# Loading and splitting two large weights in twelve small pieces inside a recurrence

### What does this kernel compute?

```
# 1. recurrence: r, k, v, w are [4, 8, 768, 48]; per head a 48x48 state
for t in range(S):
    y[t]  = r[t] @ (state + (u * k[t]) outer v[t])
    state = w[t][:, None] * state + k[t] outer v[t]
# 2. x = y as [4, 768, 384]; four attention experts, top 2 by logits x @ w_gate
for e in range(4):
    a = softmax(causal(scale * (x @ wq[e]) @ (x @ wk[e]).T))
    out += gate[e] * (a @ (x @ wv[e])) @ wo[e]
# 3. feed-forward: w_ch1 [384, 1536], w_ch2 [1536, 384]
xn = (x - mean) / sqrt(var + 1e-6) * g_ln
return x + relu(xn @ w_ch1) @ w_ch2
```

### Which lines change?

w_ch1 is loaded in nine pieces of 128x512 (262 KB), one in each of turns 1 to 9, w_ch2 in twelve pieces of 128x384 (197 KB), one in each of turns 1 to 12. They are issued after the turn's other loads and its store of y, just ahead of the small store of sums. ScalarE makes w_ch1's high pieces in turns 3 to 11 and w_ch2's in turns 2 to 13. GpSimd makes w_ch2's low pieces in turns 3 to 14, and w_ch1's after the recurrence as before. wq and wk (786 KB) move to turn 10, wv and w_gate (about 400 KB) to turn 12. wo (393 KB) moves to turn 13; it lands where its own low part will be, and no longer in the staging buffer. VectorE's low parts of the expert weights keep their place.

```diff
+        wo_home = ExitStack()
+        wo_raw = sb("wo_raw", [P, EP, DM], on=wo_home)
+        wo_home.close()
         wo_lo = sb("wo_lo", [P, EP, DM], F32R)
...
-            EXPERTS_AT = 3, 7
+            W1_AT, W2_AT, EXPERTS_AT = 1, 1, (10, 12, 13)
+
+            def load_weights(un):
+                n = un - W1_AT
+                if 0 <= n < W1_PIECES:
+                    t, part = divmod(n, CUTS)
+                    sp.dma_start(w1_piece(n)[0], w_ch1[t * P:(t + 1) * P, part * CUT:(part + 1) * CUT]
+                                 ).then_inc(w1_in[n % 4], 16)
+                n = un - W2_AT
+                if 0 <= n < FT:
+                    sp.dma_start(w2_piece(n)[0], w_ch2[n * P:(n + 1) * P, :]).then_inc(w2_in[n % 4], 16)
+                if un in EXPERTS_AT:
+                    load_expert(EXPERTS_AT.index(un))
 
             def turn(un, b, i):
                 load_sums(un, i)
-                if inner(un) and i == 1:
-                    sp.dma_start(w1_raw[:, b, :], w_ch1[bass.ds(b * P, P), :]).then_inc(raw_in[0], 16)
-                if un in EXPERTS_AT:
-                    load_expert(EXPERTS_AT.index(un))
...
                     store_y(un - 1, b, i - 1)
+                load_weights(un)
                 if exists(un + 1):
                     store_sums(un + 1, i + 1)
 
             turns(sp, turn)
-            load_expert(2)
-            sp.wait_ge(x_first, 16)
-            sp.dma_start(w2_raw[:, :, :], w_ch2.rearrange("(t p) n -> p t n", p=P)).then_inc(raw_in[1], 16)
...
+            def w2_low(n):
+
+                here, hi, lo = w2_piece(n)
+                pool.wait_ge(w2_split, n + 1)
+                pool.tensor_tensor(lo, here, hi.bitcast(F32), ALU.subtract).then_inc(w2_rest, 1)
+
+            W2_LOW_AT = 3
...
                     triangles(un, i, 1)
+                if 0 <= un - W2_LOW_AT < FT:
+                    w2_low(un - W2_LOW_AT)
...
                     pool.tensor_tensor(rstd[:, par], vare[:, par], power[:, :], ALU.pow).then_inc(rstd_ok, 1)
-                    if b == 0 and slot in LOW_AT:
-                        for n in LOW_AT[slot]:
-                            low(1, *divmod(n, CUTS))
...
-            RAW_HIGH_1, HIGH_AT = 4, 2
+            W1_HIGH_AT, W2_HIGH_AT = 3, 2
...
-                if RAW_HIGH_1 <= un < RAW_HIGH_1 + IN_LOOP:
-                    raw_high(0, *divmod(un - RAW_HIGH_1, CUTS))
+                if 0 <= un - W1_HIGH_AT < W1_PIECES:
+                    w1_high(un - W1_HIGH_AT)
+                if 0 <= un - W2_HIGH_AT < FT:
+                    w2_high(un - W2_HIGH_AT)
...
-                    if b == 0 and HIGH_AT <= rd < HIGH_AT + IN_LOOP:
-                        raw_high(1, *divmod(rd - HIGH_AT, CUTS))
...
                 if b == 0:
-                    pe.wait_ge(raw_lo[0], IN_LOOP)
+                    pe.wait_ge(w1_rest, W1_PIECES)
+                    pe.wait_ge(w2_rest, FT)
...
-                    if b == 0 and m == 0:
-                        pe.wait_ge(raw_lo[1], IN_LOOP)
```

More of the change, by code:

```diff
@@ L202, in build @@
         small_in = sem("small_in")
-        stage_in = [sem("stage_in0"), sem("stage_in1")]
+        stage_in = [sem("stage_in0"), sem("stage_in1"), sem("stage_in2")]
         stage_hi = sem("stage_hi")
@@ L214, in build @@
         khn_ok = sem("khn_ok")
[L215 to L218, removed]
+        w1_in = [sem(f"w1_in{j}") for j in range(4)]
+        w1_split = sem("w1_split")
+        w1_scaled = sem("w1_scaled")
+        w1_rest = sem("w1_rest")
+        w2_in = [sem(f"w2_in{j}") for j in range(4)]
+        w2_split = sem("w2_split")
+        w2_rest = sem("w2_rest")
         suf_ok = sem("suf_ok")
@@ L300, in build, with w1_piece, w2_piece @@
         assert KT == B - 1 and FG * KT == FT and FG * DM == F and CUT * CUTS == F
[L301 to L307, removed]
+        W1_PIECES = KT * CUTS
+        def w1_piece(n):
+            t, part = divmod(n, CUTS)
+            return [x[:, t, part * CUT:(part + 1) * CUT] for x in (w1_raw, w1_hi, w1_lo)]
+        def w2_piece(n):
+            return [x[:, n, :] for x in (w2_raw, w2_hi, w2_lo)]
         def expert_piece(n):
             hi, lo = ((wqk_hi, wqk_lo), (wvg_hi, wvg_lo), (wo_hi, wo_lo))[n]
-            t, c = (KT, KT, EP)[n], (2 * QW, VW, DM)[n]
+            if n == 2:
+                return wo_raw[:, :, :], hi[:, :, :], lo[:, :, :]
+            t, c = KT, (2 * QW, VW)[n]
             return stage[:, n % 2, 0:t * c].rearrange("p (t n) -> p t n", n=c), hi[:, :, :], lo[:, :, :]
@@ L329, in expert_loads @@
             return [(st, wo.rearrange("(a e) d n -> (e d) a n", a=EP))]
-        def landed(n):
-            return sum(len(expert_loads(m)) for m in range(n % 2, n + 1, 2))
         PREP = 3
@@ L523, in load_expert @@
             def load_expert(n):
-                if n == 2:
-                    sp.wait_ge(stage_lo, 1)
                 for dst, src in expert_loads(n):
-                    sp.dma_start(dst, src).then_inc(stage_in[n % 2], 16)
-            EXPERTS_AT = 3, 7
+                    sp.dma_start(dst, src).then_inc(stage_in[n], 16)
+            W1_AT, W2_AT, EXPERTS_AT = 1, 1, (10, 12, 13)
+            def load_weights(un):
+                n = un - W1_AT
+                if 0 <= n < W1_PIECES:
+                    t, part = divmod(n, CUTS)
+                    sp.dma_start(w1_piece(n)[0], w_ch1[t * P:(t + 1) * P, part * CUT:(part + 1) * CUT]
[5 more added lines that the diff above has]
+                    load_expert(EXPERTS_AT.index(un))
             def turn(un, b, i):
                 load_sums(un, i)
-                if inner(un) and i == 1:
-                    sp.dma_start(w1_raw[:, b, :], w_ch1[bass.ds(b * P, P), :]).then_inc(raw_in[0], 16)
-                if un in EXPERTS_AT:
-                    load_expert(EXPERTS_AT.index(un))
                 if exists(un + 3):
@@ L634, in triangles, with w1_low @@
                                    pattern=[[0, GC * 2], [1, HALF]], channel_multiplier=-1).then_inc(tri_ok, 1)
[L636 to L644, removed]
+            def w1_low(n):
+                here, hi, lo = w1_piece(n)
+                t = n // CUTS
+                pool.wait_ge(w1_split, n + 1)
+                pool.tensor_tensor(here, here, gain[:, t:t + 1].to_broadcast([P, CUT]), ALU.mult).then_inc(w1_scaled, 1)
+                pool.wait_ge(w1_scaled, n + 1)
+                pool.tensor_tensor(lo, here, hi.bitcast(F32), ALU.subtract).then_inc(w1_rest, 1)
+            def w2_low(n):
[3 more added lines that the diff above has]
+            W2_LOW_AT = 3
+            assert W2_LOW_AT + FT < NU
             pool.wait_ge(small_in, 32)
@@ L730, in by_position @@
                     pool.wait_ge(g_out[hh], S // TC * g_stores * 16)
-            LOW_AT = {1: range(5), 3: range(5, IN_LOOP)}
             turns(pool, turn)
@@ L757, in _ @@
                 first_x()
-            for b in range(KT):
-                for part in range(CUTS):
-                    low(0, b, part)
+            for n in range(W1_PIECES):
+                w1_low(n)
             for b in range(B):
@@ L839, in high, with w1_high, w2_high @@
                 staged, hi, _ = expert_piece(n)
-                act.wait_ge(stage_in[n % 2], 16 * landed(n))
+                act.wait_ge(stage_in[n], 16 * len(expert_loads(n)))
                 nc.scalar.activation(hi, staged, ACT.Copy).then_inc(stage_hi, 1)
[L843 to L850, removed]
-            RAW_HIGH_1, HIGH_AT = 4, 2
-            assert RAW_HIGH_1 + IN_LOOP < NU and HIGH_AT + IN_LOOP < ROUNDS
+            def w1_high(n):
+                here, hi, _ = w1_piece(n)
+                t = n // CUTS
+                act.wait_ge(w1_in[n % 4], n // 4 * 16 + 16)
+                nc.scalar.activation(hi, here, ACT.Copy, scale=gain[:, t:t + 1]).then_inc(w1_split, 1)
+            def w2_high(n):
+                here, hi, _ = w2_piece(n)
+                act.wait_ge(w2_in[n % 4], n // 4 * 16 + 16)
+                nc.scalar.activation(hi, here, ACT.Copy).then_inc(w2_split, 1)
+            W1_HIGH_AT, W2_HIGH_AT = 3, 2
             for j in range(PREP):
```

### What does the profiler show before the change?

One profiled execution on the slowest core, in us unless ns is written; L12 is line 12 of the kernel. 1 busy time (PEld: TensorE's weight loads), 2 busy tenths in 40 slices (PEclk: granted clock), 3 DMA queues, 4 the chain that ended last, 5 costly groups with the idle time before them and its releaser, 6 DMA issues. The chain is left out here.

```text
span 788.1 us, 17061 instructions
## 1 busy us (share of the span) xinstructions
PE 729.8 (93%) x6922; PEld 675.7 (86%) x6922; DVE 443.8 (56%) x1047; ACT 362.3 (46%) x838; POOL 172.8 (22%) x193
## 2 busy tenths in 40 slices
PE   4998789988687899999999999989999999999998
PEld 3777677878676799999779999977999998889998
DVE  6898788988665532236774222667622246764221
ACT  3677767875276322225663112466412235652210
POOL 3675666758304300000010000001100000110000
PEclk8799999999799999999999999999999999999999
DMA  6677677656000100000001000000200000000000
GB/s 159 158 153 166 169 173 193 154 92 204 1 2 1 61 11 12 21 21 1 1 1 62 21 21 1 21 1 1 62 21 11 11 21 1 1 2 1 21 21 21
DMA packets 102175, 40.83 MB, mean 52 GB/s; under 512 B 85968, under 2 KB 101456, under 8 KB 102096
## 3 DMA queue, kind: packets, MB, share of 16 engines
q1 hardware_dynamic: 101824, 38.55, 19.3%
q0 software_dynamic: 272, 1.18, 0.4%
HBM read 30.19 MB, written 9.54 MB: 50 GB/s over the span
## 5 line engine op out<-in xcount | busy, mean ns | idle before, releaser
L997 ACT ACTIVATE hT_hi<-sc_ps 128x256 fp32r<-128x256 f32 x144 | 54.9, 384 | 193.9 <-PE sc_ps L1486 193.9
L1486 PE MATMUL sc_ps<-aT_hi,w_hi 128*128 128x256 f32 x432 | 123.9, 287 | 0.0
L1486 PE MATMUL sc_ps<-aT_hi,w_lo 128*128 128x256 f32 x432 | 122.9, 284 | 0.0
L1486 PE MATMUL sc_ps<-aT_lo,w_hi 128*128 128x256 f32 x432 | 122.9, 284 | 0.0
L1331 DVE SCALAR_TENSOR_TENSOR hT_lo<-sc_ps,hT_hi 128x256 fp32r<-128x256 f32 x144 | 60.8, 424 | 73.4 <-ACT hT_hi L997 72.8
L1608 PE MATMUL tp<-w_hi,hT_hi 128*128 128x384 f32 x288 | 97.2, 338 | 0.0
L1608 PE MATMUL tp<-w_hi,hT_lo 128*128 128x384 f32 x288 | 96.8, 336 | 0.0
L1608 PE MATMUL tp<-w_lo,hT_hi 128*128 128x384 f32 x288 | 96.7, 336 | 0.0
L770 POOL TENSOR_TENSOR spread<-coef,gate 128x256 f32<-128x256 f32 x24 | 14.2, 612 | 343.8 <-issue 343.8
L1486 PEld LDWEIGHTS sc_ps<-aT_lo,w_hi 128*128 128x128 f32 x432 | 83.0, 192 | 0.0
L1486 PEld LDWEIGHTS sc_ps<-aT_hi,w_lo 128*128 128x128 f32 x432 | 83.0, 192 | 0.0
(11 more groups left out here) (185 smaller groups left out, 1726.2 us busy)
## 6 DMA issues: line engine op xcount, KB each, us to landing
nat_w<-in_w SPq DMA_DIRECT2D x16, 288.0 KB, 4.0
nat_k<-in_k SPq DMA_DIRECT2D x16, 288.0 KB, 4.0
nat_r<-in_r SPq DMA_DIRECT2D x16, 288.0 KB, 4.5
vc<-in_v SPq DMA_DIRECT2D x32, 144.0 KB, 4.0
x_scratch<-ystage SPq DMA_DIRECT2D x16, 288.0 KB, 5.0
out<-ost SPq DMA_DIRECT2D x24, 192.0 KB, 1.9
xs<-x_scratch SPq DMA_DIRECT2D x3, 1152.0 KB, 5.8
w_raw<-in_moe_w_ch SPq DMA_DIRECT2D x3, 768.0 KB, 5.1
```

What stands on the lines that cost most here:

```text
L997: nc.scalar.activation(hT_hi[:, n % FT, :], sc_ps[:, n % 4 // 2, n % 2, 0:TF], ACT.Relu).then_inc(h_hi, 1)
L1486: last = pe.matmul(o, a, c, start=(i == 0), stop=(i == len(ops) - 1), skip_group_check=True)
```

### How long did it take before?

| | |
|---|---|
| median of three runs | 790.32 us |
| profiled execution: time, span | 789.63 us, 788.1 us |
| TensorE, VectorE, ScalarE, GpSimd busy | 93%, 56%, 46%, 22% |
| between issues of adiag's load in turns 1, 3, 5, 7, 9 to the next (weights loaded in them) | 12.7, 13.0, 11.7, 11.9, 11.2 us |
| the same, turns 2, 4, 6, 8 (none loaded) | 9.9, 9.7, 9.8, 10.0 us |
| the same, turns 10, 11, 12, 13, 14 (none loaded; 13 and 14 load no r, k, w rows either) | 9.0, 9.3, 9.4, 7.6, 8.5 us |
| w_ch2, high piece 128x512 on ScalarE, x9, from 223 to 260 us | 634 ns each |
| w_ch2, low piece 128x512 on GpSimd, x9, from 239 to 265 us | about 1.28 us each |
| ScalarE's wait for TensorE before khn, 20 to 175 us | 14.3 us in 14 waits |
| DMA engines' busy share, 33 to 154 us | 0.66 to 0.86 |

### Faster or slower?

Change in run time: -0.49%.

The changed kernel takes 788.24 us (20 runs), the kernel before in the same comparison 791.98 us (20 runs). The ratio is 0.9951, 95% interval 0.9931 to 0.9971: faster by 0.5%, or 3.9 us, where 7.8 us were forecast.

What follows compares the result with a forecast made beforehand. TensorE was taken to set the end, though not full in the recurrence and the first sequence's attention. From 790.3 us, 9.7 off for attention and net 1.8 added for the recurrence gave 782.4, said as 782.5 us, range 773 to 791.

Steps and rivals of the forecast that it cites:

- The first sequence: First sequence's attention, first spread to last rstd: taking out nine ScalarE and nine GpSimd pieces saves the whole 9.7 us.
- The split's price in the recurrence: Recurrence: 12 more ScalarE pieces of some 0.5 us and 12 GpSimd of about 1 us, mostly inside waits, cost 4 us.
- The price of the transfers: Recurrence: 11 us come off for bursts of weights, 8.8 us come back for 6.3 MB in pieces behind the rows.
- The bursts: Recurrence: five turns with weights ahead of their rows were about 2.2 us longer than their neighbours, so 11 us come off.
- The added weights: Recurrence: 6.3 MB in pieces behind the rows fill gaps, at half the burst's 2.8 us per MB: 8.8 us back.
- its way to a slower kernel: Recurrence: weights right ahead of the sums store cost 2.8 us per MB (17.6 us), pieces 6; about 793 us; slower 0.12.

### Why was the prediction right about the attention and wrong about the recurrence?

**The first sequence: right.** It was said that w_ch2's nine high and nine low pieces cost the first sequence 9.7 us, the difference to the second sequence. The stretch of its attention, from GpSimd's first spread to its last rstd, fell from 51.8 to 41.8 us. With the split alone put back into the attention it took 51.7 us again, and the kernel 800.67 us instead of 788.24. The stretch ahead of it was 0.9 us shorter after the change (44.3 us), but that is within what it varied by over the other kernels (43.7 to 45.5 us), so it isn't shown to be a gain.

**The split's price in the recurrence: wrong, too high.** 4 us were charged for twelve pieces on ScalarE (about 0.5 us each) and twelve on GpSimd (1.0 us each). With the split back in the attention the kernel was 11.6 us slower (plus or minus 3.1), of which 10 us are the attention: nothing measurable had been paid. GpSimd's piece runs ahead of vdiag, where GpSimd would otherwise wait for adiag, the sums read back transposed: without the pieces its wait for adiag was 40.6 us, with them 30.4.

**The price of the transfers: wrong, and this is the step that failed.** Two terms were booked for them, 11 us off for the bursts and 8.8 us back for 6.3 MB in pieces, 2.2 us less in all. With all the loads where the change has them and only the split of w_ch2 left in the attention, the kernel took 800.67 us, a ratio of 1.0097, that is 7.7 us more than before, plus or minus 2.7. So these two terms were 9.9 us too low together. The split, 4 us too dear, cancelled part of that, which is luck and not insight: it is why 788.24 us lay only 5.7 us above the forecast and inside the stated range.

*The bursts.* 11 us were taken off, because turns with a burst of weights were 2.2 us longer than their neighbours. With w_ch2's load and split back where they were, what is left of the change (w_ch1 in pieces, expert weights later, wo in turn 13) took 793.29 us, a ratio of 0.9990 (0.9966 to 1.0014), that is 0.8 us less than before, plus or minus 1.9. By the prediction's own prices it should have been 5.5 us less: 11 us off, and 3.9 MB back at half a burst's price, 1.4 us per MB. Spreading a burst moved its time into other turns. In the profiles of the kernel before and the changed one, turns 1, 3, 5, 7 and 9 fell from 60.5 to 54.6 us together, turns 2, 4, 6 and 8 rose from 39.4 to 44.0 us, and turns 10 to 12 from 27.7 to 36.6 us. Turn 1 should not have been counted as a burst at all: it took 12.7 us with 786 KB of weights, 13.1 us with 459 KB and 12.5 us with 262 KB.

*The added weights.* Small pieces were charged half of a burst's price, since they would fill gaps; for w_ch2's 2.36 MB that is 3.3 us. Between the two kernels that differ only in when and in how many pieces w_ch2 is loaded lay 8.5 us (plus or minus 3.3). That is 3.6 us per MB (2.2 to 5.0): well above the 1.4 charged, and as much as a burst's 2.8 or more.

**The main cause.** The change gives 10.0 us in the first sequence and takes back about 6 us in the recurrence (3.9 us are left; 6.3 us in the profiles). The main part of what it takes back is due to where the weight pieces are issued: between the store of y and the small store of sums. The next turn's adiag load waits for that small store, GpSimd's vdiag for adiag, and the finishing of y for vdiag. VectorE waits for it too before it writes the next sums: in turn 10 for 2.8 us, and TensorE, which needs the state that VectorE and ScalarE make behind it, for 2.2 us. SyncE was held 28.1 us in all between these two stores, against 0.6 us before, and GpSimd's waits for adiag grew from 20.1 to 30.4 us. With the small store issued ahead of the weights and nothing else changed the kernel took 782.11 us, ratio 0.9852 (0.9813 to 0.9891), 7.8 us below the change, plus or minus 3.5; the waits for adiag fell to 14.4 us, and VectorE's wait was gone. By the times that is about all that the recurrence had lost. The profile is less generous: the recurrence ended at 184.1 us, 3.0 us sooner than after the change and still 3.3 later than before, though the profiled execution before was a quick one (789.63 us, median of 20 runs 791.98). So the order of issues is shown to be a cause, and the bytes may keep a rest. The prediction named this very delay as its way to a slower kernel, but gave it as an unlikely case, where it was the case, if not at the full price that it gave.

The sum of the waits for adiag is a sign and not the price. With the expert weights moved ahead of the rows these waits were 21.6 us instead of 30.4, but ScalarE's wait for rows was 15.4 us instead of 9.3, and the kernel, at 790.64 us, was no faster than the change.

Part of the price also came by way of TensorE's clock. From turn 10 to the end of the recurrence the changed kernel took 8.0 us more than the kernel before; 4.0 us of it are waits of TensorE, and 4.0 are longer busy time with about the same matmuls, at a mean granted clock of 0.93 against 1.00. With the small store first this stretch still took 57.8 us, at 0.94. The prediction had no term for this.

The Trainium skill says, in DMA: Bandwidth & Descriptors, section Issuing engines are not separate DMA queues, that the sequencer's time to start a DMA "is usually small relative to the DMA itself". For a single piece this trace agrees: a piece of w_ch1 took 1.2 us to issue at the median, and 4.2 us from issue to landing. But the issues add up on one engine: in turn 10 the seven issues of weights (one piece of w_ch2, six of wq and wk) held SyncE for 4.3 us, a little longer than the small store behind them took from its issue to the next issue that waits for it (3.9 us).

The Trainium skill, same page and section, says that DMAs from all engines run on the same 16 DMA engines and interleave, and that issuing on several engines saves only the time to start them. In every kernel here SyncE issues all the weights and rows, so no run shows it; weights issued by another engine, out of the way of the small store, were not tried.

**What stays open.** Turns 1 to 9 took 98.6 us after the change and 103.1 us in the kernel that differs from it only from turn 10 on. Of the 4.5 us between them 3.3 are TensorE's busy time (86.8 and 90.1 us), at a mean granted clock of 0.99 and 0.95. What sets off the waits ahead of such slow stretches, in one execution and not in another, stays open. Nor was it measured how much of the 8.5 us for w_ch2's load remains once the small store goes first.

### What carries over to other kernels?

Before spreading transfers over a loop, look for the smallest transfer in it that something waits for, and issue that one ahead of the bulk; here the order of two issues was worth 1.0%, twice what the change itself gave. A turn that is longer with a burst than without doesn't show what spreading the burst gives: price the total of the bytes over all turns, and compare with a kernel that has them elsewhere. Compute pieces on an engine that already waits in each turn, as GpSimd did for adiag, can be free: here 24 pieces had no price that could be measured.

### What was not expected of the hardware?

The same issue takes SyncE more or less time by its place. Right behind the store of y, the issue of a w_ch1 piece (128x512) took 1.2 us at the median of turns 1 to 9 (0.5 to 2.0), and the w_ch2 piece behind it 0.43 us. With the small store in between, the w_ch1 piece took 0.47 to 0.53 us, and the small store took the 1.2 us at the median instead (0.5 to 2.6), for its 6 KB. In the kernel after, turn 4:

```profile
67.79 1.46 SPq L502 DMA_DIRECT2D x_scratch<-ystage  x1
69.29 1.20 SPq L540 DMA_DIRECT2D w_raw<-in_moe_w_ch  x1
70.55 0.57 SPq L544 DMA_DIRECT2D w_raw<-in_moe_w_ch  x1
71.16 0.43 SPq L516 DMA_DIRECT2D a_scratch<-asum  x1
```

and with the small store first, turn 4:

```profile
67.92 0.60 SPq L502 DMA_DIRECT2D x_scratch<-ystage  x1
68.57 1.14 SPq L516 DMA_DIRECT2D a_scratch<-asum  x1
69.77 0.49 SPq L540 DMA_DIRECT2D w_raw<-in_moe_w_ch  x1
70.31 0.43 SPq L544 DMA_DIRECT2D w_raw<-in_moe_w_ch  x1
```

In both kernels it is mostly the issue right after the store of y that is the slow one, so the small store's own issue is longer when it goes first, and the chain is shorter all the same. Why that issue is slow was not tried.
